# Half as many transfers for inverse rows and y, the second inverse on VectorE, and the fourth duo's preparation moved into the third chain

## The edit

Before, the save of a duo's inverse writes the lanes' layout, with even and odd rows apart, and eight transfers bring each half of the rows back. After it, the save writes the rows interleaved, and four bring them back; those for the first blocks are issued by ScalarE in `bring_first` with a semaphore of their own (`first_back` is waited for in `solve`, `last_back` in `corner_last`). Four transfers of y per chunk become two. The second duo is inverted by VectorE, and the first by GpSimd. The opening prepares three duos before the first chain and gives its chains 7 banks instead of 4; the fourth duo is prepared in a new `third_stage`, where fills begin, with the fifth. `warm` adds matmuls without use in the first chain. In the stages the steps of a preparation come later by some fills. GpSimd's subtraction for the experts' weights is done in eight parts, and the last stores of out are 48 instead of 24.

```diff
-        YT = sb(sa, "YT", [ROWS, 2, NP, C])
+        YT = sb(sa, "YT", [ROWS, NP, 2, C])
-        inverse_dram = nc.dram_tensor("inverse_scratch", [NJ, 2, 64, HALF // 2, HALF], F32).ap()
-        turned_dram = nc.dram_tensor("turned_scratch", [NJ, 2, 32, HALF, HALF // 2], F32).ap()
+        inverse_dram = nc.dram_tensor("inverse_scratch", [NJ, 64, HALF, HALF], F32).ap()
+        turned_dram = nc.dram_tensor("turned_scratch", [NJ, 32, HALF, HALF], F32).ap()
...
             def begin():
...
-                for x in range(2):
-                    load_decays(1, x)
+                for j in range(1, 3):
+                    for x in range(2):
+                        load_decays(j, x)
...
                 save_blocks(0)
                 lanes(0)
                 load_last(0)
+                own(0)
+                all_parts(0)
...
                 scores(1, 1)
+                load_keys(2, 1)
                 save_blocks(1)
                 lanes(1)
-                for x in range(2):
-                    load_decays(2, x)
-                    load_keys(2, x)
-                own(0)
-                all_parts(0)
-                own(1)
-                all_parts(1)
-                save(0)
-                bring(0)
...
+                scale(2, 1)
+                turn_kb(2, 1)
+                own(1)
+                invert(1, 0)
+                scores(2, 1)
+                save_blocks(2)
+                lanes(2)
+                for part in range(1, len(CHUNKS_INV)):
+                    invert(1, part)
+                save(0)
+                bring(0)
+                own(2)
+                all_parts(2)
+                warm(10)
+                corner_first(0)
+                warm(4)
+                corner_last(0)
                 right_sides(0, 0)
+                bring_first(0)
+                warm(4)
                 solve(0, 0)
...
+            def third_stage():
+                right_sides(2, 0)
+                scan(3, 0)
+                reciprocal(3, 0, 0)
+                solve(2, 0)
...
+                store_y(2, 0)
+                split_x(0)
+                turn_kb(3, 1)
+                fill()
+                right_sides(2, 1)
+                scores(3, 1)
+                save_blocks(3)
+                lanes(3)
...
+                all_parts(3)
+                fill()
+                solve(2, 1)
+                scan(4, 0)
+                fill()
...
+                save(3)
+                scores(4, 1)
+                save_blocks(4)
+                bring(3)
...
+                corner_first(3)
+                fill()
+                corner_last(3)
+                bring_first(3)
...
             begin()
-            for j in range(2, NJ):
+            third_stage()
+            for j in range(3, NJ):
                 stage(j)
...
+            def warm(count):
+                pe.wait_ge(inv_turned, 1)
+                for _ in range(count):
+                    pe.matmul(bank[7][:, 0:128], ident, ident, start=True, stop=True)
...
                 for half in range(2):
-                    sp.dma_start(inverse_dram[j, half], lu[own_rows(half), :, :]).then_inc(inv_saved, 16)
+                    sp.dma_start(inverse_dram[j, :, half:HALF:2, :], lu[own_rows(half), :, :]).then_inc(inv_saved, 16)
...
                 for half in range(2):
-                    sp.dma_start(turned_dram[j, half], lt[half * 64:half * 64 + 32, :, :]).then_inc(inv_saved, 16)
+                    sp.dma_start(turned_dram[j, :, :, half * HALF // 2:(half + 1) * HALF // 2],
+                                 lt[half * 64:half * 64 + 32, :, :]).then_inc(inv_saved, 16)
...
-                    for half in range(2):
-                        sp.dma_start(XZ[lo:lo + HALF, :, :, half * 16:half * 16 + 16].rearrange("t x g i -> t (x g) i"),
-                                     turned_dram[j, half, par * 16:par * 16 + 16].rearrange("g t i -> t g i")
-                                     ).then_inc(xz_loaded, 16)
+                    sp.dma_start(XZ[lo:lo + HALF, :, :, :].rearrange("t x g i -> t (x g) i"),
+                                 turned_dram[j, par * 16:par * 16 + 16].rearrange("g t i -> t g i")
+                                 ).then_inc(xz_loaded, 16)
...
-                feats = x_dram[j // 2].rearrange("(q a e) (b c t) -> a e b c q t", a=2, e=D, b=NB, c=2)
+                feats = x_dram[j // 2].rearrange("(q a e) (c b t) -> a c e q b t", a=2, e=D, b=NB, c=2)
                 for par, lo in enumerate((0, C)):
-                    for x in range(2):
-                        sp.dma_start(feats[par][:, 2 * (j % 2) + x, c],
-                                     YT[lo:lo + D, x, :, :]).then_inc(y_stored, 16)
+                    sp.dma_start(feats[par, c][:, :, 2 * (j % 2):2 * (j % 2) + 2], YT[lo:lo + D, :, :, :]
+                                 ).then_inc(y_stored, 16)
```

More of the change, by code:

```diff
@@ L43, in take, with narrow @@
         return i
+    def narrow(self, count):
+        self.at = 0
+        self.count = count
     def widen(self, other):
@@ L123, in build @@
         XB_tail = [sb(sbm, f"XB_tail{i}", [128, BT], F32R) for i in range(2)]
[L124 to L129, removed]
+        second = ExitStack()
+        LN1 = sb(second, "LN1", [128, HALF, HALF])
+        LU1 = sb(second, "LU1", [128, HALF // 2, HALF])
+        LT1 = sb(second, "LT1", [128, HALF, HALF // 2])
+        PROD1 = sb(second, "PROD1", [128, 128])
+        LN2 = sb(second, "LN2", [128, HALF, HALF])
+        second.close()
         RL = [sb(sbm, f"RL{i}", [128, BT]) for i in range(2)]
@@ L249, in nothing, with order @@
             pass
-        def order(load_decays=nothing, load_keys=nothing, load_last=nothing, scan=nothing, reciprocal=nothing,
+        def order(narrow=nothing, warm=nothing, load_decays=nothing, load_keys=nothing, load_last=nothing, scan=nothing, reciprocal=nothing,
                   scale=nothing, turn_kb=nothing, scores=nothing, save_blocks=nothing, lanes=nothing, own=nothing,
-                  invert=nothing, save=nothing, bring=nothing, corner_first=nothing, corner_last=nothing,
+                  invert=nothing, save=nothing, bring=nothing, bring_first=nothing, corner_first=nothing, corner_last=nothing,
                   right_sides=nothing, solve=nothing, update=nothing, attend=nothing, output=nothing,
@@ L343, in begin @@
                 scores(2, 0)
+                reciprocal(2, 1, 1)
+                scale(2, 1)
[15 more added lines that the diff above has]
+                corner_last(0)
                 right_sides(0, 0)
-                reciprocal(2, 1, 1)
-                load_last(1)
+                bring_first(0)
+                warm(4)
                 solve(0, 0)
-                scale(2, 1)
+                warm(4)
                 update(0, 0)
-                turn_kb(2, 1)
                 attend(0, 0)
                 save(1)
-                scores(2, 1)
                 bring(1)
+                for x in range(2):
+                    load_keys(3, x)
+                for g in range(2):
+                    load_raw(g)
+                warm(4)
                 output(0, 0)
-                save_blocks(2)
                 store_y(0, 0)
-                split_up(0)
-                split_down(0)
                 right_sides(0, 1)
                 corner_first(1)
-                lanes(2)
                 solve(0, 1)
                 corner_last(1)
-                own(2)
-                all_parts(2)
                 update(0, 1)
                 right_sides(1, 0)
+                bring_first(1)
+                save(2)
+                bring(2)
                 attend(0, 1)
@@ L374, in begin @@
                     load_decays(3, x)
-                    load_keys(3, x)
+                load_last(2)
                 update(1, 0)
-                load_last(2)
+                split_up(0)
+                split_down(0)
                 attend(1, 0)
+                output(1, 0)
+                store_y(1, 0)
+                right_sides(1, 1)
+                corner_first(2)
+                solve(1, 1)
+                corner_last(2)
+                bring_first(2)
+                update(1, 1)
@@ L389, in begin @@
-                save(2)
+                update(2, 0)
+                turn_kb(3, 0)
                 scan(3, 1)
-                update(1, 1)
-                turn_kb(3, 0)
+                attend(2, 0)
                 reciprocal(3, 1, 0)
-                attend(1, 1)
-                bring(2)
+                for x in range(2):
+                    load_decays(4, x)
                 scores(3, 0)
                 reciprocal(3, 1, 1)
-                output(1, 1)
-                store_y(1, 1)
+                output(2, 0)
@@ L411, in begin @@
                 own(3)
+                all_parts(3)
[3 more added lines that the diff above has]
+                fill()
+                update(2, 1)
+                reciprocal(4, 0, 0)
+                fill()
+                attend(2, 1)
```

(117 more changed lines are left out.)

172 lines of the change are left out of this document (87 added, 85 removed).

## The computation

```python
def _attn_ref(r, k, v, w, a, b):            # all (4, 8, 768, 40)
    state = np.zeros((B, H, D, D))
    for t in range(S):
        y[:, :, t] = np.einsum('bhd,bhde->bhe', rt, state)
        Sa = np.einsum('bhde,bhe->bhd', state, at)
        state_decay = state * wt[:, :, None, :] - np.einsum('bhd,bhe->bhde', Sa, bt)
        state = state_decay + np.einsum('bhd,bhe->bhde', vt, kt)
    return y

def _moe_ref(x, w_in, w_out):               # x (3072, 320), d_ff 2048
    g = np.maximum(x @ w_in, 0.0) ** 2
    return g @ w_out

def _moe2_ref(x, domain_probs, w1, w2):     # 4 experts, F = 1024
    p = domain_probs / (domain_probs.sum(-1, keepdims=True) + 1e-09)
    for e in range(E):
        out += p[:, e:e + 1] * (np.maximum(x @ w1[e], 0.0) @ w2[e])
    return out

x = attn_out.transpose(0, 2, 1, 3).reshape(B * S, H * D)
result = _moe2_ref(_moe_ref(x, ...), ...)
```

## Baseline

| what | value |
|---|---|
| device time, median of 3 | 1533.03 us |
| profiled execution, its own time | 1532.89 us |
| its span | 1531.1 us |
| TensorE (PE) busy | 1388.8 us, 91% |
| VectorE (DVE) busy | 782.5 us, 51% |
| ScalarE (ACT) busy | 486.1 us, 32% |
| GpSimd (POOL) busy | 397.7 us, 26% |
| chain that ended last | PE 72%, DVE 11%, issue 5%, DMA 4%, POOL 4% |
| DMA | 143718 packets, 130.06 MB |

### Its profile

The page is one execution under the profiler, slowest core; times in us unless marked ns, Lnnn a source line. Parts: engine busy times, 40 slices in busy tenths (PEclk is TensorE's granted clock), DMA queues, the critical chain, the costliest instruction groups (busy, mean ns, idle before and its releaser), DMA issues.

```text
span 1531.1 us, 37390 instructions
## 1 busy us (share of the span) xinstructions
PE 1388.8 (91%) x16320; PEld 1195.3 (78%) x16320; DVE 782.5 (51%) x1137; ACT 486.1 (32%) x861; POOL 397.7 (26%) x731
## 2 busy tenths in 40 slices
PE   3187879899898989999979999999999999999999
PEld 2176757777777877778767899899899998899898
DVE  7836637767767677554565543333333333333333
ACT  1032334444544544455554312121121212121111
POOL 0525447548448356440010101010010101010000
PEclk9996689999999989999999999999999999999999
DMA  5545554764754846542533301001010101000011
GB/s 145 120 107 123 140 135 103 177 159 113 194 139 119 198 115 149 140 123 68 159 116 120 126 6 38 1 1 38 1 39 0 39 1 38 1 1 1 1 48 56
DMA packets 143718, 130.06 MB, mean 85 GB/s; under 512 B 98628, under 2 KB 113988, under 8 KB 142532
## 3 DMA queue, kind: packets, MB, share of 16 engines
q1 hardware_dynamic: 111364, 92.93, 23.2%
q10 hardware_dynamic: 32192, 34.74, 8.6%
HBM read 107.19 MB, written 20.45 MB: 83 GB/s over the span
## 4 chain that ended last, share of the span: by engine, by line
PE 72%; DVE 11%; issue 5%; DMA 4%; POOL 4%; ACT 3%; SPq 2%; ACTq 0%; DVEq 0%; POOLq 0%
PE bank L739 31%; PE bank L747 21%; PE bank L779 6%; DVE CI L845 2%; POOL LU L1287 2%; PE bank L783 2%; POOL PROD L1285 2%; PE bank L573 1%; PE bank L711 1%; PE bank L560 1%; DMA LN<-blocks_scratch 1%; PE bank L716 1%; DVE KBT L856 1%; PE bank L676 1%; ACT GH L1182 1%
## 5 line engine op out<-in xcount | busy, mean ns | idle before, releaser
L747 PE MATMUL bank<-UC,HH 128*128 128x320 f32 x1536 | 345.6, 309 | 1.4 <-DVE X L1029 1.4
L1241 ACT ACTIVATE HH<-bank 128x512 fp32r<-128x512 f32 x192 | 114.1, 598 | 523.6 <-PE bank L739 523.6
L739 PE MATMUL bank<-XC_hi,UC 128*128 128x512 f32 x768 | 270.4, 392 | 1.2 <-DVE HL L1054 1.2
L1054 DVE SCALAR_TENSOR_TENSOR HL<-bank,HH 128x512 fp32r<-128x512 f32 x192 | 132.0, 691 | 254.6 <-ACT HH L1241 254.4
L747 PEld LDWEIGHTS bank<-UC,HH 128*128 128x128 f32 x1536 | 258.6, 188 | 3.8 <-DVE X L1029 1.8
L747 PE MATMUL bank<-UC,HL 128*128 128x320 f32 x768 | 237.0, 309 | 0.0
L1303 POOL TENSOR_TENSOR UC<-RAWC,UC 128x2816 fp32r<-128x2816 f32 x8 | 50.1, 6258 | 657.8 <-ACT UC L1209 657.8
L1033 DVE SCALAR_TENSOR_TENSOR X<-bank,P,X 128x320 f32<-128x320 f32 x168 | 92.5, 551 | 171.5 <-PE bank L747 171.5
L739 PEld LDWEIGHTS bank<-XC_hi,UC 128*128 128x128 f32 x768 | 144.1, 188 | 32.5 <-DVE HL L1054 1.5
L739 PE MATMUL bank<-XB_hi,U1B 128*128 128x512 f32 x384 | 148.8, 428 | 22.7 <-DVE XB_lo L937 15.3
L1287 POOL TENSOR_TENSOR LU<-LU,PROD 128x30 f32<-128x30 f32 (+4 forms) x330 | 161.1, 488 | 25.8
(11 more groups left out here) (112 smaller groups left out, 2571.4 us busy)
## 6 DMA issues: line engine op xcount, KB each, us to landing
U1R<-in_wb ACTq DMA_DIRECT2D x46, 384.0 KB, 3.3
U2R<-in_wb ACTq DMA_DIRECT2D x46, 320.0 KB, 3.8
RAWC<-in_wc SPq DMA_DIRECT2D x8, 1408.0 KB, 6.2
KBT<-in_kb SPq DMA_DIRECT2D x24, 416.0 KB
RV<-in_rv SPq DMA_DIRECT2D x12, 832.0 KB
VU<-in_vn SPq DMA_DIRECT2D x12, 640.0 KB
LN<-blocks_scratch SPq DMA_DIRECT2D x24, 256.0 KB, 4.0
CT<-in_w SPq DMA_DIRECT2D x24, 211.2 KB
```

The lines of the kernel that those rows point to most:

```text
L739: t = pe.matmul(bank[i][:, :], lhs, rhs, start=n == 0, stop=n == len(pairs) - 1)
L747: t = pe.matmul(bank[i][:, 0:DM], g[:, f, cols], wt, start=f == 0 and n == 0, stop=f == n_f - 1 and n == 2)
L1054: dve.scalar_tensor_tensor(out=HL[step % 2][:, f, :], in0=bank[i][:, :], scalar=0.0, in1=HH[step % 2][:, f, :].bitcast(F32), op0=ALU.max, ...
L1241: act.activation(HH[step % 2][:, f, :], bank[i][:, :], ACT.Relu).then_inc(hh_c, 1)
```

## Expected

TensorE was taken as the limit from about 230 us on, with time to win in the opening: fills about 50 us earlier, less 15, net 35, plus 3 from transfers and stages; 1533 - 38 = 1495 us, range 1474 to 1520.

## Measured

Run time went up by 1.3%.

| | before | after |
|---|---|---|
| device time, median | 1531.52 us (4 runs, 1527.6 to 1534.11) | 1551.58 us (4 runs, 1548.81 to 1554.35) |
| ratio to before, 95% interval | | 1.0132, 1.0104 to 1.016 |
| profiled execution, its span | 1532.89 us, 1531.1 us | 1554.35 us, 1552.6 us |
| DMA packets | 143718 | 169350 |

The kernel is 20.1 us slower, where 38 us less was forecast. Measured again on another chip the ratio was 1.0131 (1.0111 to 1.0151).

A forecast was written before the change was run, and what follows sets the result against it.

The forecast's parts named there:

- The idle stretch of the opening: Before 230 us TensorE has only 137.1 us of work, so 92.9 us are idle and time can be won there.
- First inverse on GpSimd, saved at 65 to 70 us: In the opening, GpSimd begins the first inverse near 41 us minus the wait and needs about 32 us.
- Second inverse done by VectorE near 80 us: In the opening, VectorE prepares the third duo (some 16 us), then takes some 22 us for the second inverse.
- Four chunks at about 10 us each end near 122, where fills start instead of at 175: In the first two chains, this spacing of new states lets fills start about 50 us earlier.
- I give back 15 us: Third chain: about 10 us of TensorE for the fourth duo's preparation, and its 32 us GpSimd inverse; leaves net 35.
- if the scattered writes bring each inverse back after its corner is due: Slower case: 4 us in each of ten chains, opening gaining nothing, gives 1573; mild form above 1541; slower 0.06.
- 3 us of gain: Halved inverse and y transfers plus reordered stages, counted together, against inverse rows written in pieces of 128 and 64 bytes.

## Looking back

### Why the prediction was wrong

**The main cause.** The change moved the fourth duo's preparation from the second chain into the third, and that duo's inverse, not TensorE, sets when the fourth chain can start. Its blocks were saved 27.4 us later (183.79 against 156.36 us), GpSimd stood still for 94.97 us until they came, the inverse was saved at 227.69 instead of 203.66, and TensorE, which had done the pieces that its program places ahead of that step, waited 20.2 us for its rows. Done alone to the kernel before, this move cost 29.5 us (ratio 1.0197, 1.0177 to 1.0216). With it undone in the kernel after, the idle matmuls left out and the inverse's rows asked for ahead of the next duo's blocks, the ratio to before fell from 1.0132 to 1.0024 (0.9997 to 1.0051). Undone alone it brought no gain clear of noise (1543.84 against 1548.60 us on one chip), and together with leaving out the idle matmuls 10.0 us, since the rows then waited some 13 us behind the next duo's blocks in SyncE's order.

**The idle stretch of the opening is where time could be won: right about the idle time, wrong about what ends it.** The prediction counted 92.9 idle us of TensorE before 230 us and took the start of the pieces as what matters. But TensorE's work in the first 230 us is not what the fourth chain waits for. The chain blocks, lanes, GpSimd, save, rows is serial, and each of its steps is on the way. The third chain did end earlier, with its last y at 197.58 us instead of 217.10 and 4 up pieces through VectorE instead of 5, but it did so with the old opening too once the preparation was late (198.32 us), and this was waited away for the fourth inverse. With that late preparation the fourth chain's first y came at 271.15 us behind the old opening and at 273.11 and 266.66 us in two traces behind the new one, so the traces show no clear gain of the opening.

**First inverse on GpSimd, saved at 65 to 70 us: right** (65.65 us). **Second inverse done by VectorE near 80 us: right** (saved from 79.21 us). The opening did prepare three duos ahead of the first chain as forecast: the third duo's blocks were saved at 59.27 us.

**"Four chunks at about 10 us each end near 122, where fills start instead of at 175": wrong, and the step on which the forecast rests.** The 10 us were one spacing between new states, the shortest one. Before the change the new states of the first two chains came 17.1, 10.0 and 15.0 us apart:

```profile
90.94 0.49 DVE L884 TENSOR_TENSOR TS<-bank,ST 104x320 f32<-104x320 f32 x1 [6.69 <-PE bank L676]
...
108.03 0.49 DVE L884 TENSOR_TENSOR TS<-bank,ST 104x320 f32<-104x320 f32 x1 [4.41 <-PE bank L676]
...
118.06 0.49 DVE L884 TENSOR_TENSOR TS<-bank,ST 104x320 f32<-104x320 f32 x1 [1.05 <-PE bank L676]
...
133.08 0.49 DVE L884 TENSOR_TENSOR TS<-bank,ST 104x320 f32<-104x320 f32 x1 [1.12 <-PE bank L676]
```

After it they came at

```profile
91.76 0.49 DVE L981 TENSOR_TENSOR TS<-bank,ST 104x320 f32<-104x320 f32 x1 [11.94 <-PE bank L758]
...
106.29 0.49 DVE L981 TENSOR_TENSOR TS<-bank,ST 104x320 f32<-104x320 f32 x1 [9.18 <-PE bank L758]
...
120.11 0.49 DVE L981 TENSOR_TENSOR TS<-bank,ST 104x320 f32<-104x320 f32 x1 [0.85 <-PE bank L758]
...
142.10 0.49 DVE L981 TENSOR_TENSOR TS<-bank,ST 104x320 f32<-104x320 f32 x1 [14.10 <-PE bank L758]
```

14.5, 13.8 and 22.0 us apart, with VectorE waiting for TensorE ahead of them (up to 14.10 us). TensorE's granted clock was 0.75 from 60 to 115 us, where it was 1.00 before, and 0.65 from 115 to 150 us. The last y of the second chain was at 149.83 us, not near 122, and 8 us later than before the change, though a preparation had been taken out of this stretch. The first piece moreover stands behind the first output of the third chain (its y is at 170.76 us), and its GF, the squared hidden values, came at 179.83 us, 1.4 us later than before. With the preparation put back into the second chain it still came at 183.05 us, so it was not the preparation that held the pieces back.

**"I give back 15 us" for the fourth duo's preparation and its inverse: the mechanism was named, and its size was off.** The prediction saw that the inverse "can hold the third chain's end", and the 32 us it gave GpSimd for it were right (194.21 to 227.69 us), but it priced the delay against pieces that began 50 us early. With these at their old time nothing stood against the 27.4 us by which the blocks came later, and the move alone cost 29.5 us where 15 were given back.

**Slower "if the scattered writes bring each inverse back after its corner is due": the kernel was slower, but not for this reason.** From 300 to 820 us TensorE waited for returned rows 5.8 us in all, in 5 waits, and not 4 us in each of ten chains.

**The idle matmuls: not priced at all.** The prediction has no term for them. Leaving them out gave 5.9 us back (1542.67 against 1548.60 us on one chip), with a granted clock of 0.91 instead of 0.75 from 60 to 115 us. They did not fill the idle stretch ahead of the first chain, as they themselves waited 10.0 us for the first turned inverse; without them TensorE waited 15.7 us there for its rows. The Trainium skill, "TensorE: Matmul & The Clock Gate", "Why this matters for your kernels", advises against idle gaps between bursts of matmuls, as the clock falls back to its lower level behind them. These traces do not agree for this gap: behind the 15.7 us the clock stayed at the higher level (2.4 GHz) until 105 us, and behind the 10.0 us, with the idle matmuls, it fell at 74 us.

**"3 us of gain" in transfers and reordered stages: of the right size for the sum, as far as the traces tell, and wrong for its parts.** The new transfers alone, put into the kernel before, cost 5.0 us (ratio 1.0037, 1.0015 to 1.0058): the inverse's writes were cut into pieces of 128 and 64 bytes, DMA packets rose by 25631, and the median landing of the two saves went from 2.6 and 2.1 to 3.6 and 3.4 us. The Trainium skill, "DMA: Bandwidth & Descriptors", "Rules for kernel authors", says to coalesce many small transfers into one large. Here half as many transfers for the rows' way back and for y did not pay, with the finer pieces of the saves in the same edit. The stages gained: from the fourth chain's first y to the last GF each up piece took 6.54 to 6.62 us in six traces with the new stages, and 6.68 to 6.70 in three with the old ones, one of which had the new transfers. That is 5 to 12 us over 87 pieces, read from single executions; no run took the stages alone. Less the 5.0 us of the transfers it leaves 0 to 7 us, so the 3 us came out of a loss and a gain that the prediction had not told apart.

**What stays open.** With the preparation back in the second chain, no idle matmuls and the rows asked for first, the kernel equals before within 0.5%. There the third chain ended early again (last y at 198.74 us instead of 217.10, with 4 pieces instead of 5), but the fourth inverse was saved at 201.87 us, hardly ahead of the 203.66 of before, and the fourth chain's first y came 3.5 us later than before with a piece fewer done. So an earlier end of the third chain did not reach the fourth; whether it would with a fourth preparation that is earlier still, or with more pieces placed ahead of the wait, was not tried. Why the idle matmuls cost 5.9 us is not shown either: the fourth chain's first y came at 266.89 us without them, and at 273.11 and 266.66 us in two traces with them.

### What to carry to other kernels

Follow the serial chain through the slow helper (blocks, lanes, inverse, rows) for each duo, and see at what time its input leaves, before counting idle time of the main engine as something to be won: a preparation that is moved later is paid for once the filler work that the program places ahead of the wait is done, however much of it is left behind. Take the spacing of steps from the mean of several, not from the closest two. When undoing a cause brings less than the traces promise, look for a wait behind it that the cause had hidden, such as a request that stands behind an unrelated one in an issuing queue.

### What the runs showed of the hardware

With twenty-six matmuls of 128 columns without use, issued between about 66 and 94 us, the granted clock from 60 to 115 us was 0.71 to 0.75 in three traces, and without them 0.91 to 0.93 in three. With them TensorE fell to the lower level (1.2 GHz) from 74 us on, behind a burst that began at 66.8 us after 10.0 us of waiting; without them it fell from 105 us on. Writing a 64 KB save in pieces of 64 bytes, where each lane's 2048 bytes had been in one run, raised its median landing from 2.1 to 3.4 us.
